# Weight loads of layer two placed earlier, squares ahead of differences, copies by bank

## The edit

The raw weights of layer two's first four groups no longer have their own place behind the split weights of layer one; they are loaded into the raw weights of layer one, which are dead once those are split. So their loads are issued in tiles 2 and 3, GpSimd makes their sums in tiles 3 and 4 (before, VectorE did, in the last tile and in layer two), and ScalarE makes all their high parts (before, GpSimd made those of the first two groups). On GpSimd, the squares of y stand ahead of the differences of the next tokens. The copy of y is made bank by bank, each with its own count, and TensorE waits for the bank that it writes. The small pieces of work between the products ("extras") are put in other places in tile 0 and in the last tile.

```diff
-        for j, (split_at, raw_at) in enumerate([(W + 14336 * i, W + 14336 * i + 7168) for i in range(4)]
-                                               + [(VS + 7168, VS + 14336), (VS, VS + 21504)]):
+        for j, (hi_at, lo_at) in enumerate([(W + 14336 * i, W + 14336 * i + 7168) for i in range(4)]
+                                           + [(VS + 7168, VS + 10752), (VS, VS + 3584)]):
...
+            if j < 4:
+                wc_raw.append(w1c_pairs[j][:, :, 0:7].rearrange("p m b c -> p b m c"))
+            else:
+                wc_raw.append(at(f"wc_raw{j}", VS + 14336 + 7168 * (j - 4), [P, 7, 2, P]))
...
+                if T in (2, 3):
+                    sp.wait_ge(w1_split, PAIRS1 + 1)
+                    load_weights(2 * T - 4)
+                    load_weights(2 * T - 3)
             load_x(0)
             for j in range(3):
-                sp.wait_ge(made["p3"], N1 - PAIRS1 + 2 * j + 2)
-                load_weights(j)
                 load_wo2(j)
-            sp.wait_ge(made["p3"], N1)
-            load_weights(3)
...
+            def wc_sums(j):
+                pool.wait_ge(wraw_loaded[j], 64)
+                A11, A12, A21, A22, S1, S2, S4 = (wc_raw[j][:, b] for b in range(7))
+                for i in range(4):
+                    if i in (1, 3):
+                        pool.wait_ge(wsum_ready, 4 * j + i)
+                    dst, a, b, op = ((S1, A21, A22, ALU.add), (S2, S1, A11, ALU.subtract),
+                                     (A21, A11, A21, ALU.subtract), (S4, A12, S2, ALU.subtract))[i]
+                    nc.gpsimd.tensor_tensor(dst, a, b, op).then_inc(wsum_ready, 1)
...
             for T in range(1, WT - 1):
-                xc_sums(T + 1)
                 y_squares(2 * T - 2)
                 y_squares(2 * T - 1)
+                xc_sums(T + 1)
                 scale_s(T + 1)
-            wc_high(0, 0)
-            wc_high(0, 1)
+                if T > 2:
+                    wc_sums(2 * T - 6)
+                    wc_sums(2 * T - 5)
             xc_sums(WT)
             wo2_high()
             wo2_lower(0)
-            wc_high(1, 0)
-            wc_high(1, 1)
...
-            def copy_y(T, h):
+            def copy_y_part(T, h, a):
...
-                copy(y_sb[h][:, :, 0:n], ps[:, 4 + 2 * h:6 + 2 * h, 0:n],
+                copy(y_sb[h][:, a, 0:n], ps[:, 4 + 2 * h + a, 0:n],
                      scale=column(Y_SCALE, T)).then_inc(y_copied, 1)
...
+                if last and p in (1, 3):
+                    wc_high(p // 2, 0)
+                if last and p > 4:
+                    xc_high(T + 1, ("p2", "p6", "p4")[p - 5])
+                if p == 1 and T:
+                    copy_y_part(T - 1, 1, 0)
                 if n1:
                     g_high(n1 - 1, 1)
                 relu(n1, 0)
                 square(n1, 0)
...
                 if p == 1 and T:
-                    copy_y(T - 1, 1)
+                    copy_y_part(T - 1, 1, 1)
...
             def wc_low(j, part):
                 dve.wait_ge(wc_hi_ready, 2 * j + part + 1)
-                s = slice(0, 4) if part == 0 else slice(4, 7)
+                if j < 4:
+                    dve.wait_ge(made["p3"], N1 - PAIRS1 + 2 * j + 2)
...
-                if last and p in (2, 5):
-                    wc_sum(p // 3, 0 if p == 2 else 2)
-                    wc_sum(p // 3, 1 if p == 2 else 3)
-                if last and p == 3:
-                    normalise_part(1, 0)
-                if last and p == 4:
-                    wc_low(0, 0)
-                if last and p == 6:
-                    wc_low(1, 1)
...
-                elif r < 4:
+                elif r in (2, 3):
                     wc_sums(r + 2)
...
                 if r == 0:
-                    wc_sums(2)
+                    wc_low(1, 0)
...
-                    if p == 0 and T:
-                        pe.wait_ge(y_copied, 2 * T + th - 1)
...
+                if first and p == 0 and T:
+                    pe.wait_ge(y_copied, 4 * (T - 1) + 2 * th + a + 1)
```

More of the change, by code:

```diff
@@ L180, in build @@
         wc_hi, wc_lo, wc_raw = [], [], []
-        for j, (split_at, raw_at) in enumerate([(W + 14336 * i, W + 14336 * i + 7168) for i in range(4)]
-                                               + [(VS + 7168, VS + 14336), (VS, VS + 21504)]):
-            wc_hi.append(at(f"wc_hi{j}", split_at, [P, 7, 2, P], F16))
-            wc_lo.append(at(f"wc_lo{j}", split_at + 3584, [P, 7, 2, P], F16))
-            wc_raw.append(at(f"wc_raw{j}", raw_at, [P, 7, 2, P]))
+        for j, (hi_at, lo_at) in enumerate([(W + 14336 * i, W + 14336 * i + 7168) for i in range(4)]
+                                           + [(VS + 7168, VS + 10752), (VS, VS + 3584)]):
+            wc_hi.append(at(f"wc_hi{j}", hi_at, [P, 7, 2, P], F16))
+            wc_lo.append(at(f"wc_lo{j}", lo_at, [P, 7, 2, P], F16))
+            if j < 4:
+                wc_raw.append(w1c_pairs[j][:, :, 0:7].rearrange("p m b c -> p b m c"))
+            else:
+                wc_raw.append(at(f"wc_raw{j}", VS + 14336 + 7168 * (j - 4), [P, 7, 2, P]))
         cg = at("cg", H, [P, 2, WIDE])
@@ L407, in store_y @@
                 n, tok = half(T), token(T, h)
-                sp.wait_ge(y_copied, 2 * T + h + 1)
+                sp.wait_ge(y_copied, 4 * T + 2 * h + 2)
                 sp.dma_start(y_dram[:, :, tok:tok + n], y_sb[h][:, :, 0:n]).then_inc(y_stored[h], 16)
@@ L617, in y_squares @@
                 n, y = half(i // 2), y_sb[i % 2]
-                pool.wait_ge(y_copied, i + 1)
+                pool.wait_ge(y_copied, 2 * i + 2)
                 pool.wait_ge(y_stored[i % 2], 16 * (i // 2 + 1))
@@ L624, in y_squares @@
                 nc.gpsimd.tensor_tensor(y[:, 0, 0:n], y[:, 0, 0:n], y[:, 1, 0:n], ALU.add).then_inc(ysum_ready, 1)
[L626 to L629, removed]
-                s = slice(0, 4) if part == 0 else slice(4, 7)
-                nc.gpsimd.tensor_scalar(wc_hi[j][:, s], wc_raw[j][:, s], C_SCALE, None,
-                                        ALU.mult).then_inc(wc_hi_ready, 1)
+            def wc_sums(j):
[7 more added lines that the diff above has]
+                    nc.gpsimd.tensor_tensor(dst, a, b, op).then_inc(wsum_ready, 1)
             def wo2_high():
@@ L765, in copy_y @@
                 act.wait_ge(y_scale_ready, T + 1)
-                copy(y_sb[h][:, :, 0:n], ps[:, 4 + 2 * h:6 + 2 * h, 0:n],
+                copy(y_sb[h][:, a, 0:n], ps[:, 4 + 2 * h + a, 0:n],
                      scale=column(Y_SCALE, T)).then_inc(y_copied, 1)
+            def copy_y(T, h):
+                for a in range(CT):
+                    copy_y_part(T, h, a)
             def y_squares(i):
@@ L782, in wc_high @@
                 if j < 4:
-                    act.wait_ge(made["p3"], N1 - PAIRS1 + 2 * j + 2)
+                    act.wait_ge(made["p3"], N1 - PAIRS1 + 2 * j + 1)
                 else:
@@ L786, in wc_high @@
                 act.wait_ge(last_scale_ready, 1)
-                s = slice(0, 4) if part == 0 else slice(4, 7)
-                copy(wc_hi[j][:, s], wc_raw[j][:, s], scale=C_SCALE).then_inc(wc_hi_ready, 1)
+                copy(wc_hi[j][:, :, part], wc_raw[j][:, :, part], scale=C_SCALE).then_inc(wc_hi_ready, 1)
             def wo2_high(i):
@@ L887, in _ @@
                 into, last = p == PAIRS1 - 1, T == WT - 1
-                if n1 == 1:
-                    w1_copy_both(6)
                 ahead = 1 <= T < WT - 1
@@ L893, in _ @@
                 spare(s1, "p1", c11_ready, n1, n, n1 % 2, s1_ready)
+                if n1 == 1:
+                    w1_copy_both(6)
                 if n1:
@@ L901, in _ @@
                     wo1_squares(3)
-                if into and last:
-                    xc_high(T + 1, "p7")
                 if ahead and p > 4:
                     xc_high(T + 1, ("p2", "p6", "p5")[p - 5])
+                if last and p in (1, 3):
[4 more added lines that the diff above has]
+                    copy_y_part(T - 1, 1, 0)
                 if n1:
@@ L911, in _ @@
                     w1_copy_both(4)
-                if into and last:
-                    xc_high(T + 1, "p6")
                 if p == 1 and T:
-                    copy_y(T - 1, 1)
+                    copy_y_part(T - 1, 1, 1)
                 relu(n1, 2)
@@ L926, in _ @@
                     root_mean_square(0)
-                if last and p == PAIRS1 - 2:
-                    xc_high(T + 1, "p1")
+                if last and p in (1, 3):
+                    wc_high(p // 2, 1)
+                if last and p in (4, 5, 7):
+                    xc_high(T + 1, {4: "p1", 5: "p7", 7: "p5"}[p])
                 g_high(n1, 0)
[L930 to L934, removed]
             for r in range(N2):
@@ L1161, in wc_low @@
                 dve.wait_ge(wc_hi_ready, 2 * j + part + 1)
-                s = slice(0, 4) if part == 0 else slice(4, 7)
-                nc.vector.scalar_tensor_tensor(wc_lo[j][:, s], wc_raw[j][:, s], C_SCALE, wc_hi[j][:, s], ALU.mult,
```

(60 more changed lines are left out.)

## The program it belongs to

```python
qn = q / (norm(q, axis=tokens) + 1e-6); kn = k / (norm(k, axis=tokens) + 1e-6)
a = softmax(kn.T @ qn / tau)                       # 256 x 256
x = v @ a                                          # 6016 x 256
h = x @ w_in                                       # 6016 x 2048
g = where(h >= 1, h, where(h <= -1, 0, (h + 1) ** 2 / 4))
x = g @ w_out                                      # 6016 x 256
xn = x / sqrt(mean(x * x, axis=-1) + 1e-6) * rms_g
gate, val = xn @ w_gate, xn @ w_val                # 6016 x 1536 each
out = (gate * sigmoid(gate) * val) @ w_out2        # 6016 x 256
```

## The kernel as it stood

| what | value |
|---|---|
| median of 3 runs | 1089.12 us (1088.78 to 1089.20) |
| time of the profiled execution | 1089.16 us, span 1087.4 us |
| TensorE busy | 1042.5 us, 96% |
| VectorE busy | 914.3 us, 84% |
| ScalarE busy | 807.2 us, 74% |
| GpSimd busy | 189.0 us, 17% |
| chain that ended last | PE 65%, DVE 12%, ACT 7%, issue 7%, POOL 4% |

### One profiled run, no edit

One profiled execution on the slowest core, in us unless ns is written; L12 is line 12 of the kernel. 1 busy time (PEld: TensorE's weight loads), 2 busy tenths in 40 slices (PEclk: granted clock), 3 DMA queues, 4 the chain that ended last, 5 costly groups with the idle time before them and its releaser, 6 DMA issues.

```text
span 1087.4 us, 14762 instructions
## 1 busy us (share of the span) xinstructions
PE 1042.5 (96%) x4982; PEld 506.9 (47%) x4982; DVE 914.3 (84%) x1295; ACT 807.2 (74%) x1132; POOL 189.0 (17%) x148
## 2 busy tenths in 40 slices
PE   9989999999899999899899999999999999999998
PEld 8753344344344444444344444444444444444565
DVE  6989898898898898797999998887888888787765
ACT  6777888799799798898688767557657656656655
POOL 0179910600700700600611100000000000000000
PEclk9999999999999999999999999999999999999999
DMA  9810401301401201003123001012012011011012
GB/s 356 301 30 1 97 13 32 93 1 39 97 1 39 35 1 39 2 0 98 39 71 115 24 1 39 23 18 76 18 20 59 1 21 23 31 20 20 2 20 54
DMA packets 112700, 53.52 MB, mean 49 GB/s; under 512 B 85616, under 2 KB 100592, under 8 KB 112624
## 3 DMA queue, kind: packets, MB, share of 16 engines
q1 hardware_dynamic: 112480, 52.32, 17.1%
q10 hardware_dynamic: 144, 0.26, 0.1%
HBM read 40.24 MB, written 12.32 MB: 48 GB/s over the span
## 4 chain that ended last, share of the span: by engine, by line
PE 65%; DVE 12%; ACT 7%; issue 7%; POOL 4%; SPq 2%; DMA 2%; ACTq 0%; DVEq 0%; POOLq 0%
PE ps L1720 13%; PE ps L1721 12%; PE ps L1722 12%; PE ps L1767 4%; PE ps L1769 4%; PE ps L1768 4%; PE ps L1740 4%; PE ps L1742 4%; PE ps L1741 4%; POOL xraw L552 3%; DVE h_sb L1074 2%; DVE h_sb L1085 1%; ACT g_hi L683 1%; DMA v_raw<-in_v_dram 1%; ACT q_sb L748 1%
## 5 line engine op out<-in xcount | busy, mean ns | idle before, releaser
L683 ACT ACTIVATE s<-ps 128x512 f32<-128x512 f32 (+1 forms) x360 | 202.0, 584 | 21.1 <-PE ps L1722 19.7
L1720 PE MATMUL ps<-xc_hi,wc_hi 128*128 128x512 f16 (+1 forms) x504 | 188.9, 375 | 3.4 <-ACT s L683 1.9
L1722 PE MATMUL ps<-xc_hi,wc_lo 128*128 128x512 f16 (+1 forms) x504 | 188.8, 375 | 0.0
L1721 PE MATMUL ps<-xc_lo,wc_hi 128*128 128x512 f16 (+1 forms) x504 | 188.8, 375 | 0.0
L1740 PE MATMUL ps<-g_hi,wo_hi 128*128 128x512 f16 (+1 forms) x384 | 144.3, 376 | 20.9 <-DVE g_lo L1091 14.5
L683 ACT ACTIVATE h_hi<-cg 128x512 f16<-128x512 f32 (+1 forms) x144 | 88.8, 620 | 86.2 <-DVE cg L1197 75.2
L1742 PE MATMUL ps<-g_hi,wo_lo 128*128 128x512 f16 (+1 forms) x384 | 144.4, 376 | 0.0
L1741 PE MATMUL ps<-g_lo,wo_hi 128*128 128x512 f16 (+1 forms) x384 | 144.3, 376 | 0.0
L1091 DVE SCALAR_TENSOR_TENSOR g_lo<-h_sb,sc,g_hi 128x1024 f16<-128x1024 f32 (+1 forms) x96 | 124.7, 1298 | 21.4 <-ACT g_hi L683 21.0
L683 ACT ACTIVATE g_hi<-h_sb,sc 128x1024 f16<-128x1024 f32 (+1 forms) x96 | 108.2, 1128 | 36.3 <-DVE h_sb L1082 22.7
L1176 DVE SCALAR_TENSOR_TENSOR h_lo<-h_hi,cg 128x512 f16<-128x512 f16 (+1 forms) x144 | 97.3, 676 | 23.1 <-ACT h_hi L683 21.9
(11 more groups left out here) (203 smaller groups left out, 1868.3 us busy)
## 6 DMA issues: line engine op xcount, KB each, us to landing
y_scratch<-y_sb SPq DMA_DIRECT2D x10, 512.0 KB, 3.0
xraw<-y_scratch SPq DMA_DIRECT2D x10, 512.0 KB, 4.3
out_dram<-outT_sb SPq DMA_DIRECT2D x80, 64.0 KB, 1.9
vstage<-in_v_dram SPq DMA_DIRECT2D x64, 64.0 KB, 2.3
qk_sb<-in_q_dram SPq DMA_DIRECT2D x7, 512.0 KB, 12.9
qk_sb<-in_k_dram SPq DMA_DIRECT2D x7, 512.0 KB, 13.4
wo_raw<-in_moe_w_out_dram SPq DMA_DIRECT2D x7, 512.0 KB, 9.8
w_in_raw<-in_moe_w_in_dram SPq DMA_DIRECT2D x4, 512.0 KB, 9.9
```

What stands on the lines that cost most here:

```text
L683: return nc.scalar.activation(dst, src, ACT.Copy, **kw)
L1720: nc.tensor.matmul(dst, w_h, x_h, start=p in ("p1", "p2", "p7"), stop=False, skip_group_check=True)
L1721: nc.tensor.matmul(dst, w_h, x_l, start=False, stop=False, skip_group_check=True)
L1722: nc.tensor.matmul(dst, w_l, x_h, start=False, stop=True, skip_group_check=True).then_inc(made[p], 1)
```

## Forecast, written ahead of the run

The prediction took TensorE as the bound, busy 1042.5 of 1087.4 us, so only idle time could be won back. Terms 8 + 3 + 5 + 1 = 17 us, less 2, gave 1089.1 - 15 = 1074 us, range 1067 to 1081.

## Timing with the edit

Run time went down by 2.2%.

The kernel after the change took 1064.91 us (median of 4 runs, 1064.4 to 1065.3) against 1088.95 us of the kernel before in the same job: a ratio of 0.978, 95% interval 0.9763 to 0.9797, or 24.0 us less. The profiled execution took 1064.4 us, with a span of 1062.4 us.

The account below looks back on a forecast made before the run.

Parts of the forecast that it names:

- Squares first: Middle tiles: squares ahead of differences on GpSimd end VectorE's stand at the transpose; 8 us, at most 9.4.
- Copies by bank: Wait for y_sb, 6.4 us in five stops: half-width copies come sooner but delay g_hi a little; 3 us.
- the risk that GpSimd stretches VectorE: Middle tiles: GpSimd's moved squares and weight sums lengthen VectorE's operations, some 5 us per tile, about 1093 us; slower: 0.03.
- The clock: TensorE, whole kernel: beyond idle time, the granted clock leaves little more to win back; no size given.
- The last tile and layer two: Last tile: VectorE loses eight sums and a 2.65 us load wait, 5 us; layer two's first groups with tile 0, 1 us.
- The reshuffle in tile 0: Tile 0, priced together with layer two's first groups: 1 us for both, with doubt on the sign.
- The discount: Taken off the 17 us sum: 2 us for waits that come up behind the removed ones.

## Looking back

### Why the prediction was right in its terms and wrong in its sum

The prediction named the right places, and it said faster, but it said 15 us less where 24 was measured (1088.95 to 1064.91 us), and its range did not reach that far. **The main cause of the gain is that VectorE and ScalarE no longer hand over late in layer one, by two small edits:** squares ahead of differences on GpSimd, and the copies of y by bank. With these two alone the kernel took 1073.69 us, 15.9 us less than before; in the profiles the four middle tiles (1 to 4) fell from 335.1 to 319.3 us, and TensorE's waits in them for VectorE's low part of the activation (g_lo) from 9.4 to 1.3 us and for ScalarE's copies of the output (y_sb) from 5.0 to 1.4. The rest, 8 to 9 us, is the last tile and the start of layer two.

**The step that failed is the sizes in the sum, all on the same side.** The two edits in layer one were priced at 11 us and gave 15.9. The last tile, tile 0 and layer two were priced at 6 us and gave 8.8. And 2 us were taken off for waits that would come up behind the removed ones, and on balance none of the gain went that way.

**Squares first.** Foretold at 8 us, and 9.4 at most, from four stops of TensorE of 9.4 us for g_lo, for which VectorE stood at a transpose behind GpSimd. Alone it took off 8.5 us (1081.14); beside the copies by bank 10.4 us (1084.1 to 1073.69). The cause is as it was read: all four stops are gone, and VectorE reaches the transpose without standing.

**Copies by bank.** Foretold at 3 us. Alone they took off 5.5 us (1084.1), beside squares first 7.5 us. This is the term with the largest error. It counted half of the 6.4 us that TensorE waited for y_sb and charged the copies with a delay of g_hi; with the copies alone the wait fell to 1.1 us, g_hi started 4.66 us after the first store of y in tile 1, as before, and the wait for g_lo in the middle tiles stayed at 9.4 us.

**The two need each other, which no term had.** Squares moved forward run beside the copy of y's second half. One operation of VectorE took 1.62 us beside them instead of 0.75, ScalarE's copy came 0.86 us later, and TensorE's stop for it grew from 1.46 to 2.33 us. The Trainium skill, "SBUF — State Buffer", section "SBUF: two separate sides", says that VectorE and GpSimd share one pair of ports as an exclusive lock, and that an operation of VectorE with two inputs in that memory and one of GpSimd that reads it cannot hold it together: the one that starts first has it for its whole length and the other waits. The trace agrees in part, since that operation has two such inputs and its neighbours on VectorE, with one, kept their 0.73 and 0.68 us; which of the two waited for which it does not show. With copies by bank the late copy matters little: with both edits TensorE's waits in the middle tiles are 1.4 us for y_sb and 1.3 us for g_lo. By the medians the pair gave 1.9 us more than its parts, which is hardly clear of noise; by the profiles it is clearer: three middle tiles took 5.3 and 3.0 us less with each edit alone and 13.2 with both. The longer stops for y_sb are 2.4 us of these 4.9; the rest is open.

The forecast took the risk that GpSimd stretches VectorE as its way to a slower kernel. The stretch is real, but it is under a microsecond in a pair, not 5 us in a tile, and it was there before the change, in another place: the operation of 2.21 us beside the squares takes 1.28 us when GpSimd is idle, and the 1.71 us that the forecast called quieter stood beside GpSimd's differences.

**The clock.** The prediction said that the granted clock leaves little to win back. That held, though the profile before looks otherwise: two stretches of 3.41 us in the middle tiles ran at half clock, which by themselves are 1.7 us each of TensorE's time. They began 0.8 and 0.6 us behind the end of a stop of 2.53 us. After the change no stop in the middle tiles is over 1.5 us, and the profile has no such stretch. The first of them, in a window of 15 us of the kernel before (the clock is the 0.89, third from the end):

```profile
200.00:215.00 15.00, 12.60 (x51) 5.44 (x52) 13.96 (x16) 9.96 (x13) 8.19 (x11) 0.89 0.31 105
```

But the second middle tile, which had the same stop (2.55 us) and no such stretch, took 83.5 us against 83.9 and 83.8, and it gained the most of the three by the two edits: 4.65 us against 4.33 and 4.22. Behind its stop TensorE ran at full clock and then stood for ScalarE, which it did not do in the two tiles with the stretch:

```profile
291.89 0.39 PE L1720 MATMUL ps<-xc_hi,w1c_hi 128*128 128x512 f16 x1 [0.87 <-ACT s L683]
```

So it seems that the time which a full clock would give back there is mostly waited away again. The kernel with copies by bank alone shows the same: 82.9 and 82.9 us with such a stretch, 82.4 without. The tiles with such a stretch are 0.3 to 0.5 us longer, and this is the most that the clock can be: with both edits and no such stretch the second middle tile is still the shorter (78.9 us against 79.6 and 79.6). So about 1 us or less of the gain of 15.0 us in the middle tiles is the clock's. The whole-run times say no more: with squares first alone, executions at a mean clock of 0.993 and 0.997 took 1080.98 and 1080.93 us. That kernel has a stretch of half clock in each of its first three middle tiles; what they cost there, where no tile without one can be set beside them, is open.

**The last tile and layer two.** Foretold at 5 us for the last tile and 1 us for tile 0 and layer two. By the profiles the last tile gained 7.0 us, layer two 3.1 us and tile 0 lost 0.2. Three costs were taken apart:

- VectorE's stand for the weights' load, 2.65 us in the profile before. With the two edits and the first sums only moved behind it, the kernel took 1070.85 us, 2.8 us less than with the two edits.
- Sixteen sums of 0.43 us on VectorE. With them put back into the changed kernel it took 1068.88 us, 4.0 us more, about half in the last tile and half (2.2 us) in layer two's first groups. The prediction had counted the eight in layer two at almost nothing.
- The splits crowded into the last pair. With them put back the kernel took 1067.05 us, 2.1 us more.

They add up to 8.9 us, near the 8.8 that are to be explained; by the ratios, which allow for the kernel before taking 1088.95 to 1089.6 us beside the different kernels, it is 7.6 of 8.1. They were measured from two sides (the first without the rest of the change, the other two inside it), so that the sum closes is support and not proof. GpSimd's high parts of the first two weight groups, which moved to ScalarE, and the new places of the normalising were not tried by themselves; their cost or gain is somewhere in these three.

**The reshuffle in tile 0** gave nothing that can be seen: that tile is 0.2 us longer in the profile. It took away stops for g_lo and h_sb there, and brought a wait of 5.9 us for w1c_lo. This was not tried by itself.

**The discount.** The prediction took off 2 us for waits that come up behind the removed ones. Two did: the longer stop for y_sb with squares first alone, and in the last tile, with the copies by bank, a stop for h_sb of 2.48 us that had been 1.95. Both were met by other parts of the change. A wait also went with the removed ones: in the middle tiles that for s fell from 2.4 to 1.3 us with the two edits. The steps, 4.9 us too little for the two edits, 2.8 for the rest, and these 2, are the gap between 15 us and the 24.7 us by which the changed kernel's 1064.91 us stands below the 1089.6 us beside which the two edits were run.

### What to carry to other kernels

A work item belongs behind the arrival of its inputs and ahead of everything that it isn't ordered against: GpSimd's squares waited for differences whose tokens came two pairs later, and VectorE's sums stood for a load in the middle of its queue. When the clock fell behind a stop, price it by tiles or executions with and without the fall, not by the slower instructions: here TensorE's slower instructions were 1.7 us and the tile with them 0.3 to 0.5 us longer, since in the tile without them TensorE waited for ScalarE instead. When an edit makes two engines work at the same time, look at what the second one's delay reaches next, and judge the pair of edits, not each alone.

### What the runs showed of the hardware

Over the profiles of all eight kernels here, between 56 and 620 us of the span, there are 19 stops of TensorE of 1.98 to 2.55 us. Behind 13 of them, within 2 us of their end, the granted clock fell from 2.4 to 1.2 GHz for 3.41 us. Behind the six stops of 1.71 to 1.95 us it never did, and there was no fall without such a stop. The two levels are those that the Trainium skill gives, "TensorE: Matmul & The Clock Gate", section "What's actually happening"; no row here shows a third. Windows of 7 us in the kernel with copies by bank alone show the fall behind two stops for g_lo (start and end, length, busy times by engine, granted clock):

```profile
199.00:206.00 7.00, 5.83 (x20) 2.30 (x21) 6.91 (x7) 3.86 (x6) 6.67 (x9) 0.76 0.04 8
281.00:288.00 7.00, 4.95 (x16) 1.92 (x17) 6.91 (x7) 2.98 (x5) 6.67 (x9) 0.76 0.00 0
```

Its matmuls in such a stretch follow each other at 0.43 us instead of 0.22, as in the kernel with squares first alone:

```profile
170.25 0.38 PE L1742 MATMUL ps<-g_hi,wo_lo 128*128 128x512 f16 x1
170.47 0.38 PE L1740 MATMUL ps<-g_hi,wo_hi 128*128 128x512 f16 x1
...
171.46 0.63 PE L1720 MATMUL ps<-xs,w1c_hi 128*128 128x512 f16 x1
171.89 0.63 PE L1721 MATMUL ps<-xs,w1c_hi 128*128 128x512 f16 x1
```

Which of the equal stops is followed by it is not fixed: in the kernel before, the stops of 2.53, 2.55 and 2.53 us in the first three middle tiles were followed by it in the first and the third only. The number of falls also changes from one execution to the next, by the mean clocks: the kernel after the change ran once at a mean clock of 1.0 (1064.4 us) and three times at 0.998 (1064.73 to 1065.3 us). Of the kernel with both edits, two executions at 1.0 took 1073.6 and 1073.78 us, one at 0.998 took 1072.29 and one at 0.995 took 1074.63, so the times are not in the order of the clock.
